# Down-projections deferred to a second stage that shares TensorE with the routing, and logits taken straight from the activations

**Profile.** One profiled execution on the slowest core, in us unless ns is written; L12 is line 12 of the kernel. 1 busy time (PEld: TensorE's weight loads), 2 busy tenths in 40 slices (PEclk: granted clock), 3 DMA queues, 4 the chain that ended last, 5 costly groups with the idle time before them and its releaser, 6 DMA issues.

```text
span 1052.9 us, 16482 instructions
## 1 busy us (share of the span) xinstructions
PE 843.3 (80%) x5665; PEld 813.5 (77%) x5665; DVE 516.1 (49%) x1166; ACT 352.8 (34%) x737; POOL 228.9 (22%) x154
## 2 busy tenths in 40 slices
PE   2547999997999998999999998122322699999995
PEld 2446899997999997999999998122212699999994
DVE  7774755543655434656433333787788222222220
ACT  3233645433545334444323322200000244444431
POOL 7930000000000000000010000400000467777741
PEclk9678999998999998999999999555555799999998
DMA  8544223321023321122000000310000245555520
GB/s 214 142 89 93 42 45 58 79 47 36 13 45 65 77 41 36 42 40 37 25 30 1 1 23 23 122 58 0 0 0 1 75 136 164 164 164 164 165 83 23
DMA packets 53082, 70.16 MB, mean 67 GB/s; under 512 B 28752, under 2 KB 37712, under 8 KB 53008
## 3 DMA queue, kind: packets, MB, share of 16 engines
q1 hardware_dynamic: 44432, 44.06, 17.8%
q0 software_dynamic: 6208, 20.45, 5.9%
q10 hardware_dynamic: 2368, 4.72, 2.2%
HBM read 55.06 MB, written 9.44 MB: 61 GB/s over the span
## 4 chain that ended last, share of the span: by engine, by line
PE 72%; DVE 16%; issue 7%; ACT 2%; DMA 1%; POOL 1%; DVEq 0%; ACTq 0%; POOLq 0%
PE ps_h L1148 9%; PE ps_acc L1148 9%; PE ps_h L1150 9%; PE ps_h L1149 9%; PE ps_acc L1149 9%; PE ps_acc L1150 9%; PE ps_s L1100 4%; PE ps_y L1110 4%; PE ps_s L1215 3%; DVE log_f L907 2%; DVE cum L780 2%; PE ps_y L1115 1%; PE ps_k L1084 1%; DVE rel L786 1%; PE ps_h L1183 1%
## 5 line engine op out<-in xcount | busy, mean ns | idle before, releaser
L1148 PE MATMUL ps_h<-x_hi,w_hi 128*128 128x384 f32 x576 | 207.8, 361 | 11.1 <-issue 8.3
L1150 PE MATMUL ps_h<-x_hi,w_lo 128*128 128x384 f32 x576 | 198.2, 344 | 0.0
L1149 PE MATMUL ps_h<-x_lo,w_hi 128*128 128x384 f32 x576 | 198.2, 344 | 0.0
L836 DVE TENSOR_TENSOR g_full<-ps_h,g_full 128x384 f32<-128x384 f32 x128 | 71.3, 557 | 205.3 <-ACT g_full L674 205.1
L470 POOL DMA_DIRECT2D x_rows<-w_raw x24 | 13.1, 545 | 576.5 <-DVE logits L852 574.2
L1148 PE MATMUL ps_acc<-g_hi,w_hi 128*128 128x384 f32 x384 | 131.0, 341 | 0.0
L1149 PE MATMUL ps_acc<-g_lo,w_hi 128*128 128x384 f32 x384 | 130.0, 339 | 0.0
L1150 PE MATMUL ps_acc<-g_hi,w_lo 128*128 128x384 f32 x384 | 129.8, 338 | 0.0
L522 POOL TENSOR_TENSOR w_lo<-w_raw,w_hi 128x1536 fp32r<-128x1536 f32 x32 | 112.0, 3510 | 45.5 <-ACT w_hi L726 38.2
L1148 PEld LDWEIGHTS ps_h<-x_hi,w_hi 128*128 128x128 f32 x576 | 111.1, 193 | 13.4 <-issue 10.2
L674 ACT ACTIVATE g_full<-ps_h 128x384 f32<-128x384 f32 x128 | 62.5, 489 | 169.1 <-PE ps_h L1150 165.5
(11 more groups left out here) (165 smaller groups left out, 1484.9 us busy)
## 6 DMA issues: line engine op xcount, KB each, us to landing
w_raw<-w SPq DMA_DIRECT2D x32, 768.0 KB, 4.4
qk<-qkf SPq DMA_DIRECT2D x32, 288.0 KB, 5.3
qk<-qkf SPq DMA_DIRECT2D x32, 144.0 KB, 5.0
vals<-v SPq DMA_DIRECT2D x32, 144.0 KB, 6.7
x_rows<-w_raw POOLq DMA_DIRECT2D x24, 192.0 KB, 2.2
w_raw<-w_in POOLq DMA_DIRECT2D x4, 768.0 KB, 7.1
w_raw<-w_out POOLq DMA_DIRECT2D x4, 768.0 KB, 5.2
xT<-y_pair ACTq DMA_DIRECT2D x8, 192.0 KB, 5.9
```

Source lines behind the costliest of these rows:

```text
L836: nc.vector.tensor_tensor(g_full[:, j % 2, :], ps_h[j % 2][:, 0:BLK], g_full[:, j % 2, :], ALU.max).then_inc(g_ready, 1)
L1148: nc.tensor.matmul(to, a_hi, b_hi, start=start, stop=False)
L1149: nc.tensor.matmul(to, a_hi, b_lo, start=False, stop=False)
L1150: last = nc.tensor.matmul(to, a_lo, b_hi, start=False, stop=stop)
```

**Timings so far.**

| | us |
|---|---|
| median of 3 runs | 1056.2 (1054.43 to 1056.66) |
| span of the profiled execution | 1052.9 |
| TensorE matmul busy | 843.3 (80%) |
| VectorE busy | 516.1 (49%) |
| ScalarE busy | 352.8 (34%) |
| GpSimd busy | 228.9 (22%) |
| mean granted TensorE clock | 0.882 of full |

**Task.**

```python
# 1. gated linear attention, 8 heads of 48
state = f[t][:, None] * state + k[t] v[t]^T ;  y[t] = q[t] @ state      # f = sigmoid(f_logit)
x = y rearranged to (3072, 384)
# 2. a dense MLP with a leaky activation, width 2048
h = x @ w_in ;  g = maximum(0.01 * h, h) ;  x2 = g @ w_out
# 3. eight experts of width 1024, 384 tokens each
logits = x2 @ w_gate
for idx in argsort(-logits.flatten()):       # largest logit first
    tok, e = idx // 8, idx % 8
    if not assigned[tok] and counts[e] < 384: assigned[tok] = e; counts[e] += 1
out[mask_e] = maximum(x2[mask_e] @ w1[e], 0) @ w2[e]
```

**Modification.** The down-projections leave the loop. In the loop, g (128x384 per tile, f32) stays in a ring of eight buffers and is stored to memory, two tiles at a time (`keep`). 64 stores of 384 KB each. The logits are no longer made from x2: w_out times w_gate (2048x8) is made once, during the attention of batch 0 (`turn_out`: w_out is turned tile by tile, then multiplied by w_gate, into `gate_out`, padded to 32 columns), and the logits of a block are g times `gate_out`. That is done in groups of four f32 matmuls (`gate`), each writing its own 32 partitions of one bank; ScalarE copies the four partial sums, and three small matmuls add them up and turn them (`join_rows`). A group runs every four slots.

After the projections of the last batch a second stage runs all 128 down-projections, now with g as weights and w_out moving, so that x2 comes out with tokens on the partitions and needs no transposes. g is loaded again, two tiles at a time, into six buffers where the attention's inputs were; w_out is loaded again and split on ScalarE and VectorE during the last batch. The steps of the routing are laid between the down-projections at fixed places (`route_order`; one place is the three matmuls of one tile and 128 tokens, and there are 384). The maximum over all partitions is now made by two small matmuls instead of GpSimd. The first expert's weights are loaded and split in this stage, on ScalarE and VectorE.

```diff
+RING = 8
+PAIR_SLOTS = 4
+RAW_PAIRS = 6
+GATE_COLS = 32
+GATE_LAG = 2
+FIRST_PIECE = 40
+FIRST_LOADS = (14, 16, 30, 34)
...
                     yield "up", h, j
-                    if h == 1 and 4 <= j < 4 + ST:
-                        yield "rows", 0, j - 4, (j + 1) % 2
-
-                    behind = range(max(slot - LAG, 0), slot - LAG + 1 if slot < BLOCKS * FT - 1 else slot + 1)
-                    for hb, jb in (divmod(b, FT) for b in behind):
-                        yield "down", hb, jb
-                        if jb == FT - 1:
-                            yield "x2", hb
+                    if slot >= GATE_LAG and (slot - GATE_LAG) % 4 == 3:
+                        hb, q = divmod((slot - GATE_LAG) // 4, FT // 4)
+                        yield "gate", hb, q
+                    if slot == FT + GATE_LAG:
+                        yield "join", 0
...
-                    if 0 <= step <= STEPS:
+                    if 0 <= step < STEPS or step == STEPS and not mlp:
                         yield "attend", step
...
+                    if not mlp:
+                        if 8 <= slot <= 8 + FT:
+                            yield "turn_out", slot - 8
+                else:
+                    if 4 <= slot < 4 + FT:
+                        yield "split_out", slot - 4
+                    if 24 <= slot < 24 + GB:
+                        yield "split_g", slot - 24
-            if mlp:
+            if mlp and att:
+                yield "attend", STEPS
+                yield "ship", PAIRS - 1, slice(BLK, SEQ)
+                yield "gate", 1, FT // 4 - 1
+                yield "join", 1
+
+        def route_order():
+            at = 0
+            for gap, step in ((2, "gate"), (2, "join"), (4, "most"), (3, "spread")):
+                at += gap
+                yield at, step, 0, 0
+            for p in range(EXPERTS - 1):
+                for gap, step in ((3, "choose"), (6, "count0"), (1, "ways0"), (5, "count1"), (1, "ways1"),
+                                  (5, "count2"), (1, "ways2"), (5, "count3"), (1, "ways3"), (5, "count4"),
+                                  (1, "ways4"), (5, "rank"), (4, "fill")):
+                    at += gap
+                    yield at, step[:-1] if step[-1].isdigit() else step, p, int(step[-1]) if step[-1].isdigit() else 0
+            for gap, step in ((3, "last"), (6, "base"), (18, "permute")):
+                at += gap
+                yield at, step, EXPERTS - 1, 0
+
+        def down_order():
+            steps = list(route_order())
+            for n in range(TILES):
+                if n + GB < TILES + 1 and n > 0:
+                    yield "split_g", n + GB - 1
+                if n >= FIRST_PIECE and (n - FIRST_PIECE) % 8 == 0 and n < FIRST_PIECE + 32:
+                    yield "round_piece", (n - FIRST_PIECE) // 8
+                if n >= FIRST_PIECE and (n - FIRST_PIECE) % 2 == 1 and n < FIRST_PIECE + 32:
+                    yield "piece_rest", (n - FIRST_PIECE) // 8, (n - FIRST_PIECE) % 8 // 2
                 for s in range(ST):
-                    yield "rows", 1, s, s
+                    yield "down", n, s
+                    while steps and steps[0][0] <= n * ST + s:
+                        yield "route", *steps.pop(0)[1:]
+                if n % FT == 0 and n > 0:
+                    yield "x2", n // FT - 1
+            yield "x2", NB - 1
...
+            def keep(mb, h, pair):
+                t = mb * BLOCKS + h
+                pool.wait_ge(g_ready, t * FT + 2 * pair + 2 + 2)
+                pool.sem_inc(keep_ready, 1)
+                pool.dma_start(g_kept[bass.ds(t, 1)].rearrange("o p n -> (o p) n")[:, pair * 2 * BLK:(pair + 1) * 2 * BLK],
+                               g_full[:, 2 * pair % RING:2 * pair % RING + 2, :].rearrange("p a n -> p (a n)"))\
+                    .then_inc(g_stored[pair % PAIR_SLOTS], 16)
...
-            for g in range(2 * WPC):
+            for g in range(WPC):
                 split_weights(g)
+            for g in range(WPC + 2, 2 * WPC):
+                load_weights(g)
...
             def leak(mb, h, j):
-                if h == 1 or j >= 2:
-                    act.wait_ge(g_lo_ready, u - 1)
+                if j % 2 == 0:
+                    act.wait_ge(g_stored[j // 2 % PAIR_SLOTS], 16 * (t * 2 + j // RING + 1))
...
+            def gate(mb, h, q):
+                t = mb * BLOCKS + h
+                if h == 0 and q == 0:
+                    pe.wait_ge(gate_out_ready, 1)
+                pe.wait_ge(g_ready, t * FT + 4 * q + 4 + 2)
+                for i in range(4):
+                    f = 4 * q + i
+                    last = nc.tensor.matmul(gate_banks[h][GATE_COLS * i:GATE_COLS * (i + 1), 0:BLK], gate_out[:, f, :],
+                                            g_full[:, f % RING, :], start=q == 0, stop=q == FT // 4 - 1)
+                last.then_inc(gate_done, 1)
...
+            def join_rows(mb, h):
+                t = mb * BLOCKS + h
+                pe.wait_ge(join_ready, 1)
+                pe.wait_ge(gate_rows_ready, t + 1)
+                pe.wait_ge(logits_copied, t + 1)
+                for s in range(ST):
+                    last = nc.tensor.matmul(join_bank[:, s * EXPERTS:(s + 1) * EXPERTS],
+                                            turned[:, h, s * P:(s + 1) * P], join[:], start=True, stop=True)
+                last.then_inc(joined, 1)
...
+            def turn_out(f):
+                if f > 0:
+                    b = f - 1
+                    pe.wait_ge(out_copied, b + 1)
+                    for k in range(KT):
+                        last = nc.tensor.matmul(ps_h[0][:, b * EXPERTS:(b + 1) * EXPERTS],
+                                                turned[:, b % 2, k * P:(k + 1) * P], gate_w[:, k, :],
+                                                start=k == 0, stop=k == KT - 1)
+                if f < FT:
+                    n = f // 4
+                    if f % 4 == 0:
+                        pe.wait_ge(wraw_in[n % 2], 16 * ((WPC + n) // 2 + 1))
+                    for k in range(KT):
+                        at = f % 4 * DM + k * P
+                        last = nc.tensor.transpose(turn_banks[f % 2][:, k * P:(k + 1) * P],
+                                                   w_raw[:, n % 2, at:at + P], ident[:])
+                    last.then_inc(out_turned, 1)
...
+            def down(n, s):
+                t, j = divmod(n, FT)
+                if s == 0:
+                    if n == 0:
+                        pe.wait_ge(wout_lo_ready, FT)
+                    pe.wait_ge(g_lo_ready, n + 1)
+                    if j == 0:
+                        reached(pe, x2_copied, (t - 1) * ST)
+                rows = slice(s * P, (s + 1) * P)
+                last = three_products(x2_banks[t % 2][s][:, 0:DM],
+                                      [(g_hi[:, n % GB, rows], g_lo[:, n % GB, rows],
+                                        w_hi[:, 1, j * DM:(j + 1) * DM], w_lo[:, 1, j * DM:(j + 1) * DM])],
+                                      j == 0, j == FT - 1)
+                if s == ST - 1:
+                    last.then_inc(down_done, 1)
```

700 lines of the change are left out of this document (405 added, 295 removed).

**Forecast.** TensorE bounds the loop, last batch and experts; a VectorE-TensorE chain the routing; latencies batch 0's attention. Stages of 102.5, 372.2, 68.6, 272.4 and 225.4 sum to 1041.1 us; plus 3.3, forecast 1044, range 1005 to 1080.

**Effect.** New time over old: 0.9415, so faster.

The changed kernel takes 993.45 us (median of four runs, 989.8 to 994.4) against 1055.3 for the kernel before on the same chip: a ratio of 0.9415, 95% interval 0.939 to 0.944. The forecast was 1044 us with a range from 1005: right in direction, but with a fifth of the gain (12 us of 62).

What follows compares the result with a forecast made beforehand.

Steps and rivals of the forecast that it cites:

- The gate's price: Loop turns, last batch, second stage: a group of four f32 gate matmuls takes 1.6 us, 1.8 with going in and out.
- gates all side by side: Rival for the gate groups: the four column quarters work in parallel, 0.64 us plus 0.2 a group; 1013 us, chance 0.17.
- the attention doesn't wait: Rival for the loop turns: key transposes find the state in time, 17 us a turn go; 993 us, chance 0.07.
- The jump back of the loop: End of a loop turn: 3.67 us without work and matmuls at half clock behind it, 4.9 us in all.
- the sign of being wrong on the core: Loop turns: the forecast's core is wrong if turns fall to 110 us or stay above 135; forecast near 126.
- The wait for the state: Attention steps in the loop: transposed keys wait for VectorE's state, delayed by leak and maximum; 10 us per turn.
- The 7 us for the next pair's preparation: Loop turns: scan, set-apart copies and exponentials lose their cover; 2.3 us for each of three pairs, 7 us.
- The first term: Start of a loop turn: from its first matmul to the end of slot 4 takes 12.7 us.
- The 3 us for ScalarE's waiting for w_out: Last batch alone, slot 4: ScalarE waits for three w_out loads of 768 KB queued at once; 3 us.
- the 1.5 us at half clock: Last batch alone: matmuls running at half clock add 1.5 us.
- Two terms of 10 that cancelled: Attention of batch 0: removing half of GpSimd's weight splitting saves 10 us; sixteen turns of w_out tiles add 10.
- The rival in which the routing doesn't fit: Second stage: VectorE and TensorE waiting for each other may lose 3 us more a pass; 1065 us, chance 0.13.

Runs made afterwards that it cites:

- the wait moved: Kernel before, with TensorE's wait for VectorE's copy moved from the end of a loop turn to the next turn's first matmul: 1048.8 us.
- without the jumps: Kernel before, with TensorE's loop over three turns written out three times, the other engines keeping their loop: 1040.1 us.
- reordering: Changed kernel, with VectorE's maximum of a slot put behind the attention work of the same slot instead of ahead of it: 969.4 us.
- gates one after the other: Changed kernel, with all four matmuls of a gate group adding into the same 32 PSUM rows instead of four column quarters: 1047.7 us.
- routing last: Changed kernel, with every routing step behind the last gate and join moved behind the last down-projection: 1075.2 us.

**Why the prediction was wrong, point by point.**

**The gate's price: the main error.** "I take 1.6 us, between them" failed, since the ends lay 2.56 and 0.64 apart and I took a middle by an argument about overlap that no row supported. The group takes 0.78 us. By the prediction's own working for that case a turn shrinks by 7.6, the last batch by 6.7 and the second stage by 1: 30.5 of the 48.4 us. The rival "gates all side by side" named the right price, with 0.17. Its 1013 us were still too high because of the next two points. Another rival, "the attention doesn't wait", named 993 us, the measured time, and did so by luck: its mechanism didn't occur, since the keys wait 8.8 us a turn for the state.

**The loop's jump: the second error.** "The jump back of the loop: 3.67 us without work, and matmuls at half clock behind it" was carried over as it stood, as if it were a fixed cost of a jump. It was the loading of a loop body that didn't stay on the core, in part behind a wait, and the change itself shortened the body. The two jumps that I counted, 9.8 us, are gone. The kernel before has shown both halves: 5 us with the wait moved, 14 us without the jumps.

**The rest of the turns** is 38.8 less 22.8 and 9.8: 6 us in three turns. (The prediction named a turn of 110 us as the sign of being wrong on the core; they are 111.) The wait for the state was forecast at 10 and is 8.8; it is the one thing on which the mechanism came out as described, by the rows and by the 24 us that reordering gave back. The 7 us for the next pair's preparation were too many: the scores wait 0.46 us for each of its three set-apart copies, and the slots with the scan are already in the 8.8. The first term was right: the end of slot 4 came 12.4 us into the turn, forecast 12.7.

**The last batch alone (68.6 forecast, 58.4).** 6.7 us are the gates. The 3 us for ScalarE's waiting for w_out and the 1.5 us at half clock didn't come: TensorE has no wait in the whole stretch and a clock of 1.00, busy 58.42 of 58.42 us, so what is late on ScalarE there delays nobody.

**Attention of batch 0 (102.5, 97.8).** Two terms of 10 that cancelled; measured they are 11.7 and 5.7. The 4.7 us between forecast and profile are no more than this stage differs among profiles of unchanged instructions. The second was mis-sized because I charged the matmuls at the stage's low clock and mostly as added time, when over half of them fill idle time.

**The second stage (272.4, 278.1).** Its mechanism was right: TensorE leads, VectorE keeps up. That its size came near is in part luck, since errors of either sign met in it. The down-projections with the last gate and join took 201.6 us where the sum had 206.4 (203.6, 1.8 and 1). The routing's share was 61.6 us where it had 51.6: TensorE is busy 52.9 us longer with the routing laid in, where the sum had 36.3 for its matmuls, and idle 8.8 us, where it had 15.4 of waiting. So the routing's matmuls, with what they add to their neighbours, were priced too low and the waits too high. The tail was 15.0 instead of 14.4. The rival in which the routing doesn't fit (+3 us a pass) didn't come.

**The range** failed because its lower end weighed "side by side" against a forecast with everything else kept. Two favourable errors were possible at once, and the range gave room to one.

**What to carry to other kernels.**

When work is taken from a full engine, look for the chain on the other engines that it covered, and put that chain first in their order: here that was another 24 us, after 62 from the change itself. Price an operation that the trace doesn't show by both ends and, where a whole forecast hangs on it, don't settle in the middle. Before carrying over an idle gap at a loop's jump, look at whether instructions are being loaded there: it belongs to the length of the loop body, and falls away once the body is short enough, or when the loop is written out.

**What the runs showed of the hardware.**

Eight f32 matmul instructions of 384 columns in four column quarters take 0.78 us, and 2.69 us in one quarter. TensorE kept a loop body of 610 matmul instructions and their weight loads (five pieces, 0.08 MB) over the jump and loaded none of it again, while two longer bodies were loaded anew in each turn (seven to nine pieces), with 4.4 us without a matmul at the jump in one kernel and 8.4 in another. 576 increments of a semaphore on TensorE, laid between matmuls, lengthened a turn by some 16 us beside what the jump cost (134.3 us for the second turn with 7.6 at its jump, 110.8 without the increments). And the attention of batch 0, with the same instructions and 388 recorded matmuls, took 94.1 us at a granted clock of 0.87 in one kernel (gates one after the other) and 103.2 at 0.79 in another (routing last); what moved the clock no run shows.
